# Attention ahead of two expert layers: the output's copy, its turn and k's rounding change places within a head's step

## The edit

TensorE turns the output back in the first part, not the second, and the last key chunk in the second, not the third. ScalarE copies the output at the end of the fifth part, behind v's last piece, where it was in the first part of the next step; the copy of the turned output goes from the second part to the first. The rounding of k goes from the fifth part, three heads ahead, to the fourth part, two heads ahead. GpSimd computes what rounding left of k behind the writing of x, with waits that fix that order.

```diff
 # TensorE, step(i), behind scores(g) and turn(g - LAG, ...)
+                    if k == 0:
+                        out_T(i - 2)
                     if k == 1:
-                        out_T(i - 2)
-                    if k == 2:
                         turn_rest(i - 1)
                     if k == 3:
                         values(i - 1, (0, 1, 2))
...
 # ScalarE, step(i), behind turned(g - LAG), turned_rest(i - 1) if k == 2, and exp_(g)
                     if k == 0:
-                        out_copy(i - 2)
-                    if k == 1:
                         o_copy(i - 2)
-                    if i == 0 and k == 1:
-                        k_hi(2)
-                    if i >= 0 and k == 4:
-                        k_hi(i + 3)
+                    if i >= 0 and k == 3:
+                        k_hi(i + 2)
                     if k == 4:
+                        out_copy(i - 1)
                         squares(i)
...
 # GpSimd, k_lo(n)
                 pool.wait_ge(s_qlo, n + 1)
+                if n >= 3:
+                    pool.wait_ge(s_da, n - 2)
+                if n >= 4:
+                    pool.wait_ge(s_lp, n - 3)
+                    pool.wait_ge(s_x, X_OPS * (n - 3))
...
 # GpSimd, step(i)
                 q_hi(i + 2)
                 q_lo(i + 2)
-                k_lo(i + 2)
                 den_add(i - 1)
                 write_x(i - 2)
                 if i == 0:
                     constants()
+                    pool.wait_ge(s_con, CONSTS)
+                k_lo(i + 2)
                 split_first(i)
```

## What the kernel has to compute

```python
# attention: B, H, S, D = 4, 8, 576, 64; 32 heads
scores = scale * np.matmul(q, k.transpose(0, 1, 3, 2))
thresh = np.max(scores, axis=-1, keepdims=True) - tau
scores = np.where(scores >= thresh, scores, -1000000000.0)
attn = np.exp(scores - np.max(scores, axis=-1, keepdims=True))
attn = attn / (np.sum(attn, axis=-1, keepdims=True) + 1e-09)
x = np.matmul(attn, v)                   # then to [B * S, H * D] = [2304, 512]
# each row goes to the one of 8 experts with the largest xn @ en.T, 512 -> 1024 -> 512, ReLU
# then a dense layer 512 -> 2048 -> 512 with softplus between
```

## Baseline

| | |
|---|---|
| time, median of 3 (lowest to highest) | 1139.57 us (1139.23 to 1140.64) |
| profiled execution: its own time, its span | 1140.7 us, 1139.1 us |
| granted TensorE clock, mean of the span | 0.979 |
| busy: TensorE, VectorE, ScalarE, GpSimd | 94%, 53%, 49%, 46% |
| busy from 200 to 300 us, inside attention | 93.87, 82.53, 78.73, 65.48 us |

### One profiled run, no edit

The page is one execution under the profiler, slowest core; times in us unless marked ns, Lnnn a source line. Parts: engine busy times, 40 slices in busy tenths (PEclk is TensorE's granted clock), DMA queues, the critical chain, the costliest instruction groups (busy, mean ns, idle before and its releaser), DMA issues. The chain is left out here.

```text
span 1139.1 us, 18242 instructions
## 1 busy us (share of the span) xinstructions
PE 1068.7 (94%) x5811; PEld 852.2 (75%) x5812; DVE 599.8 (53%) x1226; ACT 557.2 (49%) x1029; POOL 521.9 (46%) x496
## 2 busy tenths in 40 slices
PE   4999999999995799999999997999999999999997
PEld 3777777777674688888888885788788788788886
DVE  5877877877872312121222222665646555565564
ACT  5777787787771312222221223545445445444453
POOL 7656787776622346447644672123132223222222
PEclk8999999999998799999999998899999999999999
DMA  4478232352203758776878673000101010010010
GB/s 120 144 221 226 79 106 73 95 174 74 61 30 116 258 185 264 270 272 227 288 263 291 229 254 130 1 19 19 38 10 28 0 46 18 10 37 20 1 38 20
DMA packets 59938, 135.35 MB, mean 119 GB/s; under 512 B 24280, under 2 KB 28120, under 8 KB 57056
## 3 DMA queue, kind: packets, MB, share of 16 engines
q0 software_dynamic: 14496, 84.94, 21.6%
q1 hardware_dynamic: 45376, 49.58, 14.4%
HBM read 76.83 MB, written 19.92 MB: 85 GB/s over the span
## 5 line engine op out<-in xcount | busy, mean ns | idle before, releaser
L1386 POOL TENSOR_TENSOR gl<-rc,gh 128x512 fp32r<-128x512 f32 (+1 forms) x80 | 92.8, 1181 | 301.1 <-ACT gh L1514 301.1
L1006 POOL TENSOR_TENSOR ring<-raw,ring 128x1024 f32 (+1 forms) x64 | 151.0, 2390 | 46.4 <-DMA ring<-raw 46.2
L582 DVE TENSOR_REDUCE nmx<-sc_ps 128x1 f32<-128x576 f32 x160 | 119.7, 748 | 55.2 <-PE sc_ps L332 54.9
L455 ACT ACTIVATE ering<-sc_ps,nmx 128x576 f32<-128x576 f32 x160 | 118.4, 740 | 14.3 <-DVE nmx L582 11.8
L1417 PE MATMUL c_h<-c_xT,ring 128*128 128x512 f32 (+2 forms) x320 | 120.9, 378 | 3.1 <-DVE c_xT L1538 3.1
L1564 DVE TENSOR_SCALAR rc<-c_h 128x512 f32<-128x512 f32 (+1 forms) x80 | 50.9, 637 | 137.5 <-ACT ea L1501 135.9
L1418 PE MATMUL c_h<-c_xT,ring 128*128 128x512 f32 (+2 forms) x320 | 120.8, 377 | 0.0
L1419 PE MATMUL c_h<-c_xT,ring 128*128 128x512 f32 (+2 forms) x320 | 119.7, 374 | 0.0
L331 PE MATMUL sc_ps<-khl,qhh 128*128 128x288 f32 x320 | 106.5, 347 | 13.5 <-POOL khl L793 12.2
L472 ACT ACTIVATE pT<-t_ps 128x512 f32<-128x512 f32 (+1 forms) x160 | 90.8, 567 | 58.0 <-PE t_ps L349 44.6
L1501 ACT ACTIVATE ea<-c_h 128x512 f32<-128x512 f32 (+1 forms) x80 | 44.4, 555 | 151.2 <-PE c_h L1419 151.2
(11 more groups left out here) (206 smaller groups left out, 2302.9 us busy)
## 6 DMA issues: line engine op xcount, KB each, us to landing
ring<-raw POOLq DMA_DIRECT2D x16, 2048.0 KB, 10.6
raw<-in_moe_w_dram POOLq DMA_DIRECT2D x14, 2048.0 KB, 9.6
q_in<-in_q_dram SPq DMA_DIRECT2D x64, 144.0 KB, 2.8
k_in<-in_k_dram SPq DMA_DIRECT2D x64, 144.0 KB, 2.8
xs<-rows_in SPq DMA_DIRECT2D x25, 256.0 KB, 3.5
slots_out<-ys SPq DMA_DIRECT2D x25, 256.0 KB, 4.0
v<-in_v_dram SPq DMA_DIRECT2D x32, 128.0 KB, 2.1
first<-in_moe_w_dram SPq DMA_DIRECT2D x2, 2048.0 KB, 12.4
```

The source lines that it names most:

```text
L455: nc.scalar.activation(flat(ering[g % 2]), halves(sc_ps[g % NS]), ACT.Exp, bias=nmx[:, g % 4, 0:1]).then_inc(s_e, 1)
L582: nc.vector.reduce_max(nmx[:, at, 0:1], halves(sc_ps[g % NS]), AX_XY, negate=True).then_inc(s_max, 1)
L1006: ins = nc.gpsimd.tensor_tensor(ring[:, bass.ds(side, 1), 2 * u + 1, w].rearrange("p o w -> p (o w)"), raw[u][:, w], ring[:, bass.ds(side, ...
L1386: nc.gpsimd.tensor_tensor(gl[:, fc % 4, 0:n], rc[fc % 2][:, 0:n], gh[:, fc % 4, 0:n].bitcast(F32), ALU.subtract).then_inc(s_gl, 1)
```

## On the chip

The edit saved 1.5% of the run time.

| | before | after |
|---|---|---|
| time, median (lowest to highest) | 1139.4 us (1138.71 to 1140.64), 4 runs | 1122.15 us (1121.44 to 1123.57), 4 runs |
| ratio to before, 95% interval | | 0.9847 (0.9833 to 0.986) |
| profiled execution: its own time, its span | 1140.7, 1139.1 us | 1121.44, 1119.8 us |
| granted TensorE clock, mean of the span | 0.979 | 0.984 |

The kernel became 17.3 us faster, 1.5%. The forecast was 1127 us, between 1118 and 1135.

What follows compares the result with a forecast made beforehand. TensorE, nearly always busy, was taken to bound attention, held back by ScalarE answering in order. 0.59 us a head less 0.25 given back, net 0.34 times 32 heads, about 11 us: 1127 us, range 1118 to 1135.

Steps and rivals of the forecast that it cites:

- Step 1: First two parts of a step: TensorE's waits for the output copy and the turn buffer go, 0.59 us a head.
- Step 2: Given back in attention: v's first pieces waiting and ScalarE late with the output copy, 0.25 us a head together.
- v's first pieces waiting for the copy of the last key chunk: Its turn moves a part earlier, but ScalarE's copy stands behind the third part's turn copy: 0.15 us a head back.
- ScalarE being late in steps with squares: ScalarE late with the new output copy in those steps: 0.1 us a head given back.
- Step 3: k's rounding leaves the crowded end of the fifth part; its 0.8 us fit where ScalarE stood idle 1.42 us.
- Step 4: GpSimd's lower half of k comes late in the step, still a whole step before its use; no time given.
- GpSimd being late where scatters fall: Slower case with last chunk's copy as clock: 0.8 us a head new waits, 1146 us; slower by over 0.2%: 0.05.

## Review

### Why the prediction was right in its direction and took too little

**The main cause.** TensorE sets the pace of attention, and in every head's step it waited twice for ScalarE: 0.36 us ahead of turning back the output, for the output's copy, and some 0.27 us ahead of a turn of probabilities, for the turn buffer to be emptied (9.7 and 6.1 us over 27 heads). The change took both away: 2.5 and 0.2 us are left over as many heads. The part of the step that held both waits took 2.76 us before, and the same work takes 1.78 us now. An ordinary step fell from 10.12 to 9.52 us in the mean, 15.5 us over the 26 ordinary steps, of 17.3 us in all (1139.4 to 1122.15). That the two waits and not something else made it is shown by the runs: with only the output's copy early and both turns in their old places, the second wait stayed and the kernel took 1130.2 us; with k's rounding moved alone, both stayed and it took 1137.9 us.

**Step 1, two waits of 0.59 us a head removed: the right waits, but this term was too small by 0.39 us.** The forecast took the idle time shown before the two instructions for all that the waits cost. By the starts of TensorE's scores, the same scores, turn and turning back took 0.98 us less without the two waits (2.76 to 1.78). With only the output's copy early they took 2.13, so about 0.63 us was the output's wait and 0.35 the turn buffer's. A part of what the idle time leaves out is that the first transposes behind each wait were shown longer, 0.76 for 0.66 us and 0.66 for 0.60; the rest was not taken apart (the profile only models where a matmul ends).

**Step 2, 0.25 us a head given back: too small as well, and at other places.** The forecast put 0.15 us on v's first pieces waiting for the copy of the last key chunk, because that chunk's turn moved a part earlier, and 0.1 us on ScalarE being late in steps with squares. Neither is in the trace: the copy ended at 222.70 and v's pieces began at 222.87 with no wait, and steps with squares are as short as the others. Given back are three other waits. In nearly every step the last key chunk's turn, now right behind the turned output in the shared bank, waits for ScalarE to copy that output: its weight load is shown idle for 0.17 us, and the part takes 1.52 us, about 0.2 more than its work without a wait (0.97 for scores and a turn alone; 0.35 for that chunk's turn, by which the third part became shorter). In every second step scores then wait some 0.3 us for VectorE's mask, which makes that step 9.58 us long. In the others, of 9.38 us, a turn in the fourth part waits about 0.12 us for the turn buffer. That is about 0.42 us a head. With the turn put back in the third part the kernel took 1122.7 us, the same as with the whole change, because a wait for the turn buffer came in place of the first of these.

**The sum.** The net is 0.60 us a head in the ordinary steps, where 0.34 was forecast: the first term was 0.39 too small and the second 0.17, and the two errors in part cancel. That the time fell within the range is in part luck of this kind. The sum of the forecast gives 1128.7 us (1139.6 less 32 times 0.34); it named 1127, 1.7 lower, with no term for that. The 0.26 us that were missing come to 6.8 us over the 26 ordinary steps, about the 6.5 us by which the sum was too high.

**Step 3, the rounding of k fits where ScalarE stood idle: right, and worth far more than the forecast said.** The forecast took it as a side matter. It is what lets the early copy be early: ScalarE's list runs in order, and with the rounding's 0.78 us left in the fifth part ahead of the output's copy, the copy ended too late, TensorE waited 0.32 us again, ordinary steps took 9.85 us in the mean, and the kernel took 1134.3 us. That is 12 us more than with the whole change; in the profiled execution some 3 us of the loss lie in a longer first head and not in this wait. With the output's moves but all of k's work as before it took 1137.6 us, only 2.9 less than before (a ratio of 0.9975, 0.9964 to 0.9986).

**Step 4, GpSimd has a whole step to spare: right only because its order was changed with it.** With GpSimd's old order and everything else changed the kernel took 1129.4 us: 1.5 us in the first two heads, where the constants came late, and 6.2 us in one step, where the lower half of k waited 5.81 us for scattered rows and held up the denominators behind it: TensorE waited 3.9 us and then ran for a while at the lower clock. GpSimd being late where scatters fall, which the forecast named on its way to a slower kernel, is thus there, but the change had closed it.

**What was not forecast.** The first two heads gained 1.5 us. The old order on GpSimd took this back with all else changed (21.69 us for the two heads, 21.70 before, 20.20 after). TensorE there works behind a pause of 2.91 us before and 2.55 after, and then at the lower of its two levels (1.2 GHz for 2.4), with most matmuls of scores at 0.44 us, where they took 0.29: the granted clock was 0.50 from 22 to 28 us before and is 0.50 from 23 to 26 us after. The mean from 20 to 30 us is 0.66 before and 0.83 after. The clock alone does not explain the gain: with GpSimd's old order that mean was 0.83 too. The three steps in which ranks are computed gained nothing (11.38 before, 11.48 to 11.55 after). There the wait for the output's copy is still in the trace after the change, 0.68 us at 119.91 us: the copy stands behind an exponential on ScalarE's list, and that waited 0.48 us for VectorE, which was choosing a batch's experts. No run tried to undo this. Behind attention the profiled executions differ by another 2.6 us, about as much as executions of one kernel do among themselves (2.1 us), and nothing is concluded from it.

### What to carry to other kernels

Where a busy engine waits a little for another in every step, look at what stands ahead of the awaited instruction on the other engine's list: the copy here could only come early because a longer instruction that nobody waited for went to where ScalarE was idle. Try the halves of such a change alone before judging either; here they gave 2.9 and 2.5 us, and 17 together. Price a wait by how much longer the work around it takes than the same work elsewhere: here that was 0.98 us, where the idle times summed to about 0.6. When an instruction is moved on one engine, move what depends on it on the third engine too, behind the work that others wait for.

### What the runs showed of the hardware

A short VectorE instruction can last as long as GpSimd's beside it. The comparison of 128 x 40 elements took 0.20 us with GpSimd idle and 1.57 us where it began inside a GpSimd subtraction of 2.36 us, ending 0.07 us after it. The Trainium skill, "SBUF — State Buffer", section "SBUF: two separate sides", says that VectorE and GpSimd share a pair of ports as an exclusive lock, for which an instruction with two SBUF inputs contends with a GpSimd instruction that reads SBUF, and the later one waits in full; the 1.57 us agree with that. Not every GpSimd instruction did this: inside GpSimd's scaling of q by one factor per row, which reads SBUF too and took 1.73 us, the same comparison took 0.20 us (with k's rounding back in the fifth part, and with GpSimd's old order). Why those two kinds differ was not tried.

A VectorE scaling of 8 x 64 elements took 0.26 to 2.23 us in the kernels of this study. With a scaling of 8 x 512 before it, it took 1.48 us in the changed kernel, with a first head of 10.02 us, and 4.27 to 4.28 us beside GpSimd's fills in the two kernels with a first head of 13.27 us.

ScalarE took its list in order throughout: with k's rounding back in the fifth part, v's last piece ended at 65.51 us, but the output's copy started only at 66.22, behind the rounding that had started at 65.55. The Trainium skill, "PSUM — Partial Sum Buffer", section "Engine vs sequencer instructions", states such a strict first-in-first-out queue for ScalarE, and the trace agrees.
